# Channel attention and FFN on one core: both softmaxes and folds placed ahead of the FFN, folds as fp32r products, a 4-slot input ring

## The diff under test

- The ring of q and k has four slots instead of eight. Squares go to PSUM (banks of the FFN's first layer), one instruction for q and one for k, with one buffer each. Once a batch is summed, VectorE adds its three slices of squares to one, and TensorE sums one slice instead of three for the norms.
- w_out is loaded in four parts behind chunks 4 to 7 of the 32 chunks and w_in in four parts behind chunks 14 to 17, into the same four buffers. Both, and the attention's probabilities, are split into hi and lo. GpSimd makes the lo parts of w_out, w_in and the first step's v, and the first step's sums of v.
- The fold is three fp32r products of 512 columns where it was one float32 product. Batch 0's fold, batch 1's norms and softmax now run between the last chunk and FFN step 0; batch 1's fold runs in step 0's pair 0, into the banks of the output, four groups ahead of and four behind the pair's last products.
- Each batch has its own buffer of folded weights. The factors of batch 1 are made in steps 7 and 8, one per two pairs, instead of one per pair in step 7.

```diff
-RING = 8
+RING = 4
...
-        ident = sb("ident", [P, P])
...
-            squares = [sb(f"squares{s}", [P, 2, ROWS, C], stack=early) for s in range(2)]
-            square_sum = [sb("square_sum0", [P, 2, ROWS, C], stack=early)]
-            wo_raw = sb("wo_raw", [P, FK, C], stack=early)
-            square_sum += [sb("square_sum1", [P, 2, ROWS, C], stack=early)]
+            square_sum = [sb(f"square_sum{b}", [P, 2, ROWS, C], stack=early) for b in range(B)]
+            w_raw = sb("w_raw", [P, PARTS, FK * C // PARTS], stack=early)
+            w_in_hi = sb("w_in_hi", [P, CK, F], F32R, stack=early)
+            w_in_lo = sb("w_in_lo", [P, CK, F], F32R, stack=early)
+            scores = sb("scores", [P, CK, C], stack=early)
+            ident = sb("ident", [P, P], stack=early)
...
+        ps_squares = [ps_h[:, 2 * i:2 * i + 2, :].rearrange("p a (r c) -> p (a r) c", c=C) for i in range(2)]
+        ps_fold = [ps_h, ps_o]
...
+        reload_at = {max(2 * pair - 1, 0): pair for pair in range(PAIRS)}
...
-            for m in range(CHUNKS):
-                load_chunk(0, m)
-            sp.dma_start(tau_col[:], bass.AP(tau.tensor, 0, [[0, P], [1, 1]])).then_inc(tau_loaded, 16)
-            for m in range(6):
-                load_chunk(1, m)
-            sp.dma_start(w_in_raw[:], w_in.rearrange("(c p) f -> p c f", p=P)).then_inc(w_in_loaded, 16)
-            for m in range(6, 10):
-                load_chunk(1, m)
-            load_v(0, 0)
-            for n in range(WO_PARTS):
-                f = slice(n * FK // WO_PARTS, (n + 1) * FK // WO_PARTS)
-                sp.dma_start(wo_raw[:, f, :], w_out.rearrange("(f p) c -> p f c", p=P)[:, f, :]).then_inc(
-                    wo_loaded[n], 16)
-            for m in range(10, CHUNKS):
-                load_chunk(1, m)
+            w_out_parts = w_out.rearrange("(n f p) c -> n p f c", p=P, n=PARTS)
+            w_in_parts = w_in.rearrange("(c p) (h f) -> c h p f", p=P, f=PART)
+            for g in range(B * CHUNKS):
+                load_chunk(g // CHUNKS, g % CHUNKS)
+                if 4 <= g < 4 + PARTS:
+                    n = g - 4
+                    sp.dma_start(w_raw[:, n, :].rearrange("p (f c) -> p f c", c=C), w_out_parts[n]).then_inc(
+                        wo_loaded[n], 16)
+                if g == 8:
+                    sp.dma_start(tau_col[:], bass.AP(tau.tensor, 0, [[0, P], [1, 1]])).then_inc(tau_loaded, 16)
+                    load_v(0, 0)
+                if 14 <= g < 14 + PARTS:
+                    n = g - 14
+                    sp.wait_ge(wo_split, n + 1)
+                    sp.dma_start(w_raw[:, n, :], w_in_parts[n // 2, n % 2]).then_inc(w_in_loaded[n], 16)
...
+            for n in range(PARTS):
+                pool.wait_ge(wo_rounded, n + 1)
+                nc.gpsimd.tensor_tensor(wo_part(wo_lo, n), w_raw[:, n, :], wo_part(wo_hi, n).bitcast(F32),
+                                        ALU.subtract).then_inc(wo_split, 1)
+            pool.wait_ge(v_loaded, 64)
+            nc.gpsimd.tensor_tensor(t_raw[:, 0, :], b12_raw, b11_raw, ALU.subtract).then_inc(v_step, 1)
+            nc.gpsimd.tensor_tensor(t_raw[:, 2, :], b22_raw, b12_raw, ALU.subtract)
+            pool.wait_ge(v_step, 1)
+            nc.gpsimd.tensor_tensor(t_raw[:, 1, :], b22_raw, t_raw[:, 0, :], ALU.subtract).then_inc(v_step, 1)
+            pool.wait_ge(v_step, 2)
+            nc.gpsimd.tensor_tensor(t_raw[:, 3, :], b21_raw, t_raw[:, 1, :], ALU.subtract).then_inc(v_summed, 1)
+            pool.wait_ge(v_rounded, 1)
+            nc.gpsimd.tensor_tensor(b_lo[0][:, B11:B22 + 1, :], v_raw[:, 1:4, :],
+                                    b_hi[0][:, B11:B22 + 1, :].bitcast(F32), ALU.subtract).then_inc(v_split, 1)
+            pool.wait_ge(v_rounded, 2)
+            for two in (slice(0, 2), slice(2, 4)):
+                to = slice(T1 + two.start, T1 + two.stop)
+                nc.gpsimd.tensor_tensor(b_lo[0][:, to, :], t_raw[:, two, :], b_hi[0][:, to, :].bitcast(F32),
+                                        ALU.subtract).then_inc(v_split, 1)
+            for n in range(PARTS):
+                pool.wait_ge(w_in_rounded, n + 1)
+                nc.gpsimd.tensor_tensor(w_in_part(w_in_lo, n), w_raw[:, n, :], w_in_part(w_in_hi, n).bitcast(F32),
+                                        ALU.subtract).then_inc(w_in_split, 1)
...
             def sum_norms(b):
                 pe.wait_ge(consts_made, 2)
-                pe.wait_ge(chunk_added, CHUNKS * (b + 1))
-                for r in range(ROWS):
-                    nc.tensor.matmul(ps_norm[:, 0:C], ones[:, :], square_sum[b][:, 0, r, :],
-                                     start=(r == 0), stop=(r == ROWS - 1))
+                pe.wait_ge(rows_added, b + 1)
+                nc.tensor.matmul(ps_norm[:, 0:C], ones[:, :], square_sum[b][:, 0, 0, :], start=True, stop=True)
                 for c in range(CK):
-                    for r in range(ROWS):
-                        mm = nc.tensor.matmul(ps_norm[:, C + 2 * c:C + 2 * c + 2],
-                                              square_sum[b][:, 1, r, c * P:(c + 1) * P], ones[:, 0:2],
-                                              start=(r == 0), stop=(r == ROWS - 1))
+                    mm = nc.tensor.matmul(ps_norm[:, C + 2 * c:C + 2 * c + 2],
+                                          square_sum[b][:, 1, 0, c * P:(c + 1) * P], ones[:, 0:2],
+                                          start=True, stop=True)
                 mm.then_inc(norms_summed, 1)
             def turn_probs(b):
                 pe.wait_ge(probs_ready, CK * (b + 1))
                 for j in range(CK):
                     for c in range(CK):
-                        mm = nc.tensor.transpose(ps_turn[b][:, (j * CK + c) * P:(j * CK + c + 1) * P],
+                        mm = nc.tensor.transpose(ps_turn[:, (j * CK + c) * P:(j * CK + c + 1) * P],
                                                  scores[:, c, j * P:(j + 1) * P], ident[:])
                 mm.then_inc(probs_turned, 1)
-            def fold(n, bank):
-                f, c = n // CK, n % CK
+            def fold(b, n):
+                f, c = slice(n // CK * BANK, (n // CK + 1) * BANK), slice(n % CK * P, (n % CK + 1) * P)
+                if n >= 4:
+                    pe.wait_ge(wp_copied, FOLDS * b + n - 3)
+                out = ps_fold[b][:, n % 4, :]
                 for j in range(CK):
-                    mm = nc.tensor.matmul(ps_h[:, bank, :], probs[:, j, c * P:(c + 1) * P],
-                                          w_in_raw[:, j, f * BANK:(f + 1) * BANK], start=(j == 0), stop=(j == CK - 1))
+                    nc.tensor.matmul(out, probs_hi[:, j, c], w_in_hi[:, j, f], start=(j == 0), stop=False)
+                    nc.tensor.matmul(out, probs_hi[:, j, c], w_in_lo[:, j, f], start=False, stop=False)
+                    mm = nc.tensor.matmul(out, probs_lo[:, j, c], w_in_hi[:, j, f], start=False, stop=(j == CK - 1))
                 mm.then_inc(wp_summed, 1)
...
-            def step(it, par, opening=False, folding=False, reloaded=False):
+            def step(it, par, opening=False, reloaded=False):
                 pe.wait_ge(v_split, 3 * it + 3)
                 for pair in range(PAIRS):
                     n = PAIRS * it + pair
                     if opening:
                         pe.wait_ge(a_split, pair + 1)
-                    if reloaded and pair == PAIRS - 1:
-                        pe.wait_ge(a_split, 2 * PAIRS)
-                    if folding and pair == 0:
-                        pe.wait_ge(probs_copied, 2)
-                    if folding and pair > 0:
-                        pe.wait_ge(wp_copied, FOLDS + pair)
+                    if reloaded:
+                        pe.wait_ge(a_split, PAIRS + pair + 1)
                     first_products(n, pair, par)
                     if opening and pair == 0:
-                        sum_norms(1)
+                        pe.wait_ge(probs_split, 2)
+                        for group in range(FOLDS // 2):
+                            fold(1, group)
                     else:
                         if opening and pair == 1:
-                            pe.wait_ge(scores_copied, 1)
-                            pe.wait_ge(norms_copied, 1)
+                            pe.wait_ge(wo_split, PARTS)
+                            pe.wait_ge(wp_copied, 2 * FOLDS)
                         first_outputs(n - 1, it if pair else it - 1, (pair - 1) % PAIRS)
-                    if opening and pair == PAIRS - 1:
-                        pe.wait_ge(u_made, n + 2)
-                        turn_probs(1)
-                    if folding:
-                        pe.wait_ge(u_made, n + 2)
-                        fold(pair, BANK_P6)
                     last_products(n, pair, par)
-                    if not (opening and pair == 0):
+                    if opening and pair == 0:
+                        for group in range(FOLDS // 2, FOLDS):
+                            fold(1, group)
```

(271 more changed lines are left out.)

56 lines of the change are left out of this document (21 added, 35 removed).

## What the kernel has to compute

```
q, k, v: (2, 6016, 256)   tau: scalar   w_in: (256, 2048)   w_out: (2048, 256)
qn = q / (norm(q, axis=1) + 1e-6);  kn = k / (norm(k, axis=1) + 1e-6)
s = kn^T @ qn / tau                  # (2, 256, 256), summed over the 6016 rows
a = softmax(s, last axis)            # divisor + 1e-9
x = (v @ a).reshape(12032, 256)
h = x @ w_in
out = (h * sigmoid(h)) @ w_out       # (12032, 256)
```

## Where the time went without the edit

| | |
|---|---|
| time, median of 3 runs | 1122.53 us (1122.49 to 1123.59) |
| profiled execution, its own time | 1122.82 us |
| span of its profile | 1121.0 us |
| TensorE (PE) busy | 1110.2 us, 99% |
| weight loads (PEld) busy | 1077.0 us, 96% |
| VectorE (DVE) busy | 741.4 us, 66% |
| ScalarE (ACT) busy | 639.3 us, 57% |
| GpSimd (POOL) busy | 3.5 us |
| granted TensorE clock | 1.00 over the whole span |
| DMA in 0 to 20, 20 to 40, 40 to 60, 60 to 80 us | 333, 399, 387, 364 GB/s |

### Profiler output for the unedited kernel

One profiled execution on the slowest core, in us unless ns is written; L12 is line 12 of the kernel. 1 busy time (PEld: TensorE's weight loads), 2 busy tenths in 40 slices (PEclk: granted clock), 3 DMA queues, 4 the chain that ended last, 5 costly groups with the idle time before them and its releaser, 6 DMA issues.

```text
span 1121.0 us, 16733 instructions
## 1 busy us (share of the span) xinstructions
PE 1110.2 (99%) x6244; PEld 1077.0 (96%) x6244; DVE 741.4 (66%) x1161; ACT 639.3 (57%) x941; POOL 3.5 (0%) x9
## 2 busy tenths in 40 slices
PE   8999999999999999999999999999999999999998
PEld 7877988899999999999999999999999999999998
DVE  6668984556667666666688766666666666666654
ACT  6557765456555555555566655555555556555544
POOL 1000000000000000000000000000000000000000
PEclk9999999999999999999999999999999999999999
DMA  9980000000000101010000001010000000010000
GB/s 352 390 317 27 1 28 28 1 29 28 28 28 9 47 0 55 0 55 0 27 28 24 32 1 57 1 55 0 27 27 27 27 27 27 0 55 0 27 0 28
DMA packets 29706, 54.00 MB, mean 48 GB/s; under 512 B 2784, under 2 KB 21216, under 8 KB 29408
## 3 DMA queue, kind: packets, MB, share of 16 engines
q1 hardware_dynamic: 29664, 53.49, 13.5%
HBM read 41.16 MB, written 12.32 MB: 48 GB/s over the span
## 4 chain that ended last, share of the span: by engine, by line
PE 80%; DVE 6%; ACT 2%; issue 1%; DVEq 0%; ACTq 0%
PE ps_o L331 14%; PE ps_o L329 14%; PE ps_o L330 14%; PE ps_h L302 12%; PE ps_h L304 12%; PE ps_h L303 12%; PE ps_h L295 1%; DVE g_lo_b L692 1%; DVE h_a L703 1%; DVE h_a L706 1%; DVE u L699 1%; DVE h_b L729 0%; DVE a_lo_rest L652 0%; DVE h_b L727 0%; DVE a_lo_rest L649 0%
## 5 line engine op out<-in xcount | busy, mean ns | idle before, releaser
L302 PE MATMUL ps_h<-b_hi,a_hi_rest 128*128 128x376 f32 x672 | 227.2, 338 | 0.5 <-DVE h_a L703 0.5
L304 PE MATMUL ps_h<-b_hi,a_lo_rest 128*128 128x376 f32 x672 | 224.0, 333 | 0.0
L303 PE MATMUL ps_h<-b_lo,a_hi_rest 128*128 128x376 f32 x672 | 223.3, 332 | 0.0
L727 DVE TENSOR_TENSOR h_b<-ps_h,u 128x376 f32<-128x376 f32 x128 | 70.2, 549 | 179.2 <-PE ps_h L304 179.1
L329 PE MATMUL ps_o<-g_hi_b,wo_hi 128*128 128x376 f32 x512 | 171.6, 335 | 0.5
L331 PE MATMUL ps_o<-g_hi_b,wo_lo 128*128 128x376 f32 x512 | 171.4, 335 | 0.0
L330 PE MATMUL ps_o<-g_lo_b,wo_hi 128*128 128x376 f32 x512 | 171.3, 334 | 0.0
L329 PE MATMUL ps_o<-g_hi_a,wo_hi 128*128 128x376 f32 x512 | 171.0, 334 | 0.0
L331 PE MATMUL ps_o<-g_hi_a,wo_lo 128*128 128x376 f32 x512 | 170.8, 334 | 0.0
L330 PE MATMUL ps_o<-g_lo_a,wo_hi 128*128 128x376 f32 x512 | 170.3, 333 | 0.0
L699 DVE TENSOR_TENSOR u<-ps_h,u 128x376 f32<-128x376 f32 x128 | 70.3, 549 | 146.5 <-ACT u L506 134.1
(11 more groups left out here) (90 smaller groups left out, 1709.6 us busy)
## 6 DMA issues: line engine op xcount, KB each, us to landing
v_raw<-v_t_dram SPq DMA_DIRECT2D x64, 188.0 KB, 2.7
out_t_dram<-out_sb SPq DMA_DIRECT2D x32, 376.0 KB, 2.9
qk<-q_dram SPq DMA_DIRECT2D x30, 384.0 KB, 7.8
qk<-k_dram SPq DMA_DIRECT2D x30, 384.0 KB, 9.3
w_in_raw<-w_in_dram SPq DMA_DIRECT2D x1, 2048.0 KB, 9.8
wo_raw<-w_out_dram SPq DMA_DIRECT2D x4, 512.0 KB, 9.5
qk<-q_dram SPq DMA_DIRECT2D x2, 256.0 KB, 4.3
qk<-k_dram SPq DMA_DIRECT2D x2, 256.0 KB, 5.3
```

The lines of the kernel that those rows point to most:

```text
L302: nc.tensor.matmul(ps_h[:, bank, 0:TOK], w_hi, x_hi, start=start, stop=False, skip_group_check=True)
L303: nc.tensor.matmul(ps_h[:, bank, 0:TOK], w_hi, x_lo, start=False, stop=False, skip_group_check=True)
L304: return nc.tensor.matmul(ps_h[:, bank, 0:TOK], w_lo, x_hi, start=False, stop=stop, skip_group_check=True)
```

## Measured

Change in run time: -0.22%.

The changed kernel took 1120.39 us (median of 9 runs, 1118.78 to 1121.52) against 1122.79 us for the kernel before on the same chips: ratio 0.9978, 95% interval 0.9968 to 0.9989. That is 2.4 us less, where 8 were forecast. The span of the profiled execution is 1118.0 us against 1121.0.

What follows compares the result with a forecast made beforehand. TensorE was taken to bound the kernel nearly throughout. 11.5 us off and 4 us on gave 7.5 to 8 us less: 1114.5 us, range 1108 to 1121.5.

Steps and rivals of the forecast that it cites:

- batch 0's exponentials: In the scoring, the single squares buffer ties ScalarE to VectorE; exponentials come about 1 us later than TensorE wants them.
- Waits for chunks: During the scoring, weights squeezed between early chunks with only four slots cost about 1.5 us.
- The strongest rival: Loads in scoring: four slots, transfers still landing in 9.3 us, about 10 us over 28 chunks, 1126 us; slower, chance 0.08.
- the folds: Folding of weights: 48 fp32r matmuls take about 11.0 us instead of 13.9, 2.9 less per fold, 5.8 for two.
- the norms: Norms' sums on TensorE: about 1.0 us a batch instead of 2.86, 3.7 us less for two batches.
- the chain ahead of step 0: Before FFN step 0: fold, exponentials, transposition, last copies and first factor no longer hide behind scoring, about 1.5 us more.
- the stalls of step 0: FFN step 0: small stalls come to about 5 us, of which perhaps 2 go, since the making of factors stays.
- renewal over two steps: Making batch 1's factors over two FFN steps instead of one changes little; no size given.

## Review

### Why the prediction was wrong

The forecast was 1114.5 us, 8 less than before (its terms add up to 7.5); the range from 1108 to 1121.5 held the 1120.39 us, but the gain was 2.4 us. The work taken from TensorE was right. Two costs were too low, one of them by far, and two gains were too low as well. That the kernel became faster at all is in part luck: the two gains brought 5.4 us more than forecast (3.0 and 2.4, below), and without that it would have been about 3 us slower than before.

- **Main cause, the step that failed: batch 0's exponentials "come about 1 us later than TensorE wants them".** They came 5.6 us too late. The change gives squares a single buffer for q and one for k, so that ScalarE's squares of chunk 21 wait for VectorE's adds of chunk 20, which stand behind VectorE's whole softmax work; the exponentials stand behind those squares. The maximum was ready at 67.9 us and the exponentials began at 71.78. TensorE stood idle from 67.3 to 72.9 us, and had only half its clock (granted 0.50, 1.2 GHz) from 69.6 to 76.4 us. Against the kernel before, the two together cost 7.7 us in the spans (5.77 up to the transposition, 1.93 from there to the end of scoring). With only the exponentials moved ahead of chunk 21's squares the wait fell to 2.1 us, so this order is 3.5 of the 5.6 us. The rest goes with the late square root, which ScalarE took 6.5 us after TensorE had begun the norms and not 2.7, behind two roundings of w_in; no run moves it alone, and none gives the squares a second buffer again. With nothing changed but the place of the transposition on TensorE, two chunks later, 6.3 us came back (1114.05 against 1120.39 us), the wait fell to 0.7 us and the clock stayed whole; with the ring back at eight slots and the exponentials moved ahead of chunk 21's squares the kernel took 1112.8 us, while eight slots without that move took 1118.76.
- **The half clock was not in the forecast at all.** It argued with waits only. In the traces the transposition took 1.12 us at half clock against 0.60 before, and from it to the end of scoring 1.9 us were lost. The Trainium skill, TensorE: Matmul & The Clock Gate, section "Part 1: The HAM clock gate", says that the array's clock is passed in full or at half depending on how busy TensorE has lately been; by that rule, the trace agrees: 0.50 behind the wait of 5.6 us and 1.00 where the wait was 0.7 us.
- **Waits for chunks, put at 1.5 us, cost 4.0 us by batch 0's norms.** DMA ran at 388 GB/s with a share of 1.05 from 20 to 36 us, and TensorE waited there three times (0.5, 0.6 and 2.3 us; by the starts of its matmuls each break cost about 0.2 us more). The strongest rival, that four slots do not cover the way of a transfer, fell: landing took 5.9 us and not 9.3, and eight slots took only 0.4 us off the waits for chunks. With v's 0.75 MB loaded later, the chunk behind the longest of these waits came 1.3 us earlier, so what is loaded beside the chunks is a part of it; how much w_out costs was only argued.
- **Right: the folds, the norms, and the chain ahead of step 0.** 48 fp32r matmuls took 113.09 - 101.80 = 11.3 us (11.0 forecast) against 13.9, and the norms 0.80 us against 2.55 (forecast 1.0 against 2.86). The last copies and the first factor, which scoring no longer hides, held TensorE for 1.3 us ahead of step 0 (1.5 forecast).
- **Too small: the stalls of step 0.** Of small stalls counted at 5 us, "perhaps 2" would go; they all went. From step 0's start to the first copy of an output half the time is 1.2 us longer, although 11.0 us of batch 1's fold came in and 2.6 us of norms, 0.5 of a transposition and 1.7 of a fold group went: 1.2 - 11.0 + 4.8 = -5.0 us of stalls. The making of the factors, which stayed in step 0, was not what had held TensorE there. That leaves batch 1's softmax work among VectorE's and ScalarE's FFN work; this is by elimination, no run has it alone.
- **Wrong: "renewal over two steps changes little".** The stretch of the spans in which batch 1's factors are made, now over two steps instead of one, is 2.4 us shorter (247.0 against 249.3).

Summed from the spans: ahead of step 0, 4.0 + 7.7 + 0.2 us lost and 1.8 gained by batch 0's norms; from step 0 on, 5.0 gained by stalls, 5.8 by work (11.0 us of fold came into step 0, 4.8 us of other work left it, and seven fold groups, 12.0 us, left step 1) and 2.4 by the renewal. 11.9 - 1.8 - 5.0 - 5.8 - 2.4 = -3.1 us, against -3.0 in the spans.

### What to carry to other kernels

When a double buffer between two engines becomes a single one, follow the program order of both through the next long piece of work of either: what stands behind the first blocked instruction is late too, even if it needs nothing of it. Here one number in ScalarE's order (3.1 us) or one in TensorE's (6.3 us) was worth more than the whole change (2.4 us). A wait of TensorE of several us is to be priced with the slower clock that follows it (here 1.9 us for a wait of 5.6), and loads that are pulled forward into a stretch where DMA is full can come out of the bound engine's time (here v's load held back a chunk by 1.3 us).

### What the runs showed of the hardware

The granted clock of TensorE fell from 1.00 to 0.50 at 69.6 us, while it stood idle for 5.6 us, and stayed there until 76.4 us, although TensorE worked again from 72.9 us. Shorter waits had this too, but not each: with the exponentials one chunk earlier the clock fell for 3.4 us behind a wait of 2.7 us for a chunk, 1.1 us after TensorE had begun to work again, and stayed whole behind one of 2.1 us for the exponentials; in the changed kernel it stayed whole behind one of 2.3 us.

A recorded clock of 1.00 did not always go with the full rate. In both kernels the first matmuls of the scoring, up to 7.5 us, start 0.43 us apart, although the granted clock is recorded as 1.00 (7 of them in the 3 us from 4.4 us on, 15 in the 3 us from 12 us on, where they start 0.22 us apart). 0.43 us is their distance where 0.50 is recorded, too. Whether the record or something else accounts for the slow start stays open; both kernels have it, so it explains no difference between them.

A small operation of VectorE took longer beside GpSimd: q_scale + 1e-6 on 128x256 took 0.71 us while GpSimd was splitting w_in (until 63.5 us), and 0.29 us where GpSimd was idle. It took 0.70 to 0.71 us beside GpSimd's work in all five kernels of the experiments too, and 0.29 in both of its executions in the kernel before. The minimum, median and maximum of its two executions:

```profile
L638 DVE TENSOR_SCALAR q_scale<-q_scale x2: 295/502/710, 63.0 to 102.5; 128x256 f32<-128x256 f32 x2
```

The Trainium skill, SBUF — State Buffer, section "Who interferes with whom", tells of a pair of SBUF ports that VectorE and GpSimd take in turn, each for a whole instruction; by that rule, the trace agrees: this operation ended at 63.7 us, just after GpSimd's did. The same section says that an instruction of VectorE with one input in SBUF, outside its two-port modes, does not meet GpSimd there, and the trace agrees: the adds of squares, which take one of their inputs from PSUM, took 948 ns in the median and 959 at most, with GpSimd at work or not.
